# A fifth place for first-layer expert weights, an earlier load of expert 3's, and a swapped operand place, in a fused attention, mixture-of-experts and feed-forward kernel

**Trace summary.** How to read it: one execution, slowest core, us unless ns; L and a number is a source line. 1 busy time by engine, 2 the same in 40 slices (tenths; PEclk the granted TensorE clock), 3 DMA queues, 4 the chain that set the end, 5 groups by cost and what they waited for, 6 DMA issues and landing times.

```text
span 536.6 us, 7349 instructions
## 1 busy us (share of the span) xinstructions
PE 473.0 (88%) x2658; PEld 314.1 (59%) x2658; DVE 306.6 (57%) x500; ACT 306.1 (57%) x465; POOL 128.1 (24%) x83
## 2 busy tenths in 40 slices
PE   5489999999999999999868586677897989998996
PEld 3366676666667666665522122133785868877874
DVE  5255655655565556554452111049999788888840
ACT  2378787878878787777341000017555567666650
POOL 3040303040302103000000000061334445554450
PEclk9999999999999999999989877789899999999998
DMA  9796736896659754800394999920000020002002
GB/s 197 168 202 143 166 90 151 228 297 151 147 125 361 156 127 93 242 8 0 133 420 153 402 395 389 359 100 1 1 0 0 1 78 1 0 0 78 0 1 78
DMA packets 49328, 75.67 MB, mean 141 GB/s; under 512 B 24752, under 2 KB 27696, under 8 KB 48688
## 3 DMA queue, kind: packets, MB, share of 16 engines
q1 hardware_dynamic: 48792, 73.85, 46.8%
q10 hardware_dynamic: 504, 1.39, 1.1%
HBM read 51.45 MB, written 3.15 MB: 102 GB/s over the span
## 4 chain that ended last, share of the span: by engine, by line
PE 74%; DVE 9%; DMA 8%; issue 4%; ACT 3%; POOL 1%; ACTq 0%; DVEq 0%; POOLq 0%
PE unit L300 32%; PE o_acc L300 24%; PE unit L926 13%; DMA w<-in_moe_w 6%; DVE fu L826 2%; PE o_acc L892 2%; DVE g L837 2%; DVE fe L821 1%; PE o_acc L954 1%; PE unit L997 1%; DVE nmax L703 1%; POOL g_lo L521 1%; DMA op<-bit 1%; ACT fe L640 1%; DMA turned<-in_q 1%
## 5 line engine op out<-in xcount | busy, mean ns | idle before, releaser
L703 DVE TENSOR_REDUCE nmax<-unit 128x1 f32<-128x768 f32 x96 | 91.8, 956 | 91.0 <-PE unit L300 90.2
L556 ACT ACTIVATE probs<-unit,shift,keep 128x768 f32<-128x768 f32 x96 | 95.6, 996 | 54.2 <-DVE shift L706 54.2
L300 PE MATMUL unit<-op 128*128 128x512 f32 (+1 forms) x384 | 93.6, 367 | 5.9 <-DMA op<-bit 5.9
L521 POOL TENSOR_TENSOR g_lo<-g,g_hi 128x1024 fp32r<-128x1024 f32 x24 | 73.0, 3040 | 91.4 <-ACT g_hi L647 91.4
L926 PE MATMUL unit<-ident,probs 128*128 128x128 f32 x576 | 83.0, 281 | 4.4 <-ACT probs L556 4.2
L926 PEld LDWEIGHTS unit<-ident,probs 128*128 128x128 f32 x576 | 63.7, 142 | 38.5 <-ACT probs L556 23.0
L565 ACT COPY turned<-unit 128x768 f32<-128x768 f32 x96 | 76.6, 798 | 0.7 <-PE unit L926 0.7
L300 PE MATMUL o_acc<-turned,vn 128*64 128x384 f32 x384 | 72.1, 498 | 0.0
L300 PEld LDWEIGHTS unit<-op 128*128 128x128 f32 x384 | 60.0, 194 | 15.5 <-issue 10.7
L300 PE MATMUL unit<-wo_hi,g_hi 128*128 128x512 f32 x96 | 39.1, 408 | 12.4 <-DVE m_pack L815 5.5
L837 DVE TENSOR_TENSOR g<-fv,fr 128x1024 f32<-128x1024 f32 x24 | 45.8, 1908 | 3.8 <-ACT fr L656 3.8
(11 more groups left out here) (123 smaller groups left out, 605.4 us busy)
## 6 DMA issues: line engine op xcount, KB each, us to landing
w<-in_moe_w SPq DMA_DIRECT2D x16, 2048.0 KB, 11.4
op<-cuts SPq DMA_DIRECT2D x31, 384.0 KB
op<-cuts SPq DMA_DIRECT2D x31, 192.0 KB
w_in_sb<-in_moe_w_in SPq DMA_DIRECT2D x1, 4096.0 KB, 17.9
wo_raw<-in_moe_w_out SPq DMA_DIRECT2D x2, 2048.0 KB, 17.6
vn<-in_v SPq DMA_DIRECT2D x8, 384.0 KB, 3.3
out_x<-stage SPq DMA_DIRECT2D x12, 256.0 KB, 2.4
qn<-in_q SPq DMA_DIRECT2D x14, 192.0 KB, 4.1
```

The lines of the kernel that those rows point to most:

```text
L300: return nc.tensor.matmul(out_, lhsT, rhs, start=start, stop=stop, skip_group_check=True)
L521: gp.tensor_tensor(g_lo[n % 2][:, :], g[n % 2][:, :], g_hi[n % 2][:, :].bitcast(F32), ALU.subtract).then_inc(g_lo_done, 1)
L556: sc.activation(probs[i % 3][:, :], unit("S", i)[:, 0:S], ACT.Exp, bias=shift[:, g % 4, t:t + 1], scale=keep[:, g % 4, t:t + 1], accum_out ...
L703: ve.tensor_reduce(nm, unit("S", i)[:, 0:S], AX.X, ALU.max, negate=True).then_inc(max_done, 1)
```

**Timings so far.**

- median of 3 runs: 533.44 us (531.22, 533.44, 535.92)
- the profiled execution: 538.4 us, its span 536.6 us
- granted clock of PE, mean: 0.959
- busy share of the span: PE 88%, DVE 57%, ACT 57%, POOL 24%
- DMA: 75.67 MB, mean 141 GB/s

**Task.**

```python
def _moe_ref(x, phi, w1, w2):          # x 1536 x 512, phi 512 x 32, w1 8 x 512 x 1024, w2 8 x 1024 x 512
    logits = x @ phi
    d = np.exp(logits - logits.max(0, keepdims=True))
    d /= d.sum(0, keepdims=True) + 1e-09
    slot_input = (d.T @ x).reshape(E, S_per_e, D)     # 8 experts, 4 slots each
    for e in range(E):
        h = np.maximum(slot_input[e] @ w1[e], 0.0)
        slot_out[e] = h @ w2[e]
    c = np.exp(logits - logits.max(1, keepdims=True))
    c /= c.sum(1, keepdims=True) + 1e-09
    return c @ slot_out.reshape(n_slots, D)
```

**Modification.** Four edits. The operand places 0 and 2 now lie in the region of `w_in_sb` and place 1 in the attention region, where place 2 was. Heads 14 and 15 use places 2 and 0, so the attention region holds no operands once the scores of head 13 are done. The load of w1 of expert 3 moves from behind `w_in` to directly behind w1 of expert 2, with a wait for those scores. A fifth w1 place lies in `x_nat`, behind the three small tiles `si_part`, `si_t` and `so_t` (declared earlier in the code, at the same addresses). Expert 4's w1 goes there, and its load waits for `si_done` and is no longer part of the list. Experts 5 and 7 take places 0 and 1 in place of 1 and 0.

```diff
-        op = [sb(f"op{n}", [P, 4, S], F32R, at=e_at if n < 2 else None) for n in range(PLACES)]
+        op = [sb(f"op{n}", [P, 4, S], F32R, at=None if n == 1 else e_at) for n in range(PLACES)]
...
-        w1_sb = [sb(f"w1_{n}", [P, C, F], at=[a]) for n, a in enumerate((ring_at, ring_at + SLOT, att_at, fourth_at))]
+
+        s_at = [x_at[0]]
+        si_part = sb("si_part", [P, DM], at=s_at)
+        si_t = sb("si_t", [P, C, NS], at=s_at)
+        so_t = sb("so_t", [P, C, 4, NS], at=s_at)
+        assert s_at[0] + W1 <= x_at[0] + 4 * 2 * B * T * HALF
+        w1_sb = [sb(f"w1_{n}", [P, C, F], at=[a]) for n, a in enumerate(
+            (ring_at, ring_at + SLOT, att_at, fourth_at, s_at[0]))]
...
-        W1_PLACE, W2_PLACE = (0, 1, 2, 3, 0, 1, 3, 0), (0, 1, 2, 0, 1, 2, 0, 1)
+        W1_PLACE, W2_PLACE = (0, 1, 2, 3, 4, 0, 3, 1), (0, 1, 2, 0, 1, 2, 0, 1)
...
-        w1_in, w2_in = sems("w1_in0 w1_in1 w1_in2 w1_in3"), sems("w2_in0 w2_in1 w2_in2")
+        w1_in, w2_in = sems("w1_in0 w1_in1 w1_in2 w1_in3 w1_in4"), sems("w2_in0 w2_in1 w2_in2")
...
             load_w1(2)
+            sp.wait_ge(keys_done, T * (G - 2))
+            load_w1(3)
 
             sp.wait_ge(normed, G)
             load_w2(2)
             sp.dma_start(w_in_sb[:, :, :], w_in.rearrange("(c p) f -> p c f", p=P)).then_inc(w_in_in, 16)
-            load_w1(3)
-
-            for layer, e in ((1, 4), (1, 5), (2, 3), (2, 4), (1, 6), (2, 5), (1, 7), (2, 6), (2, 7)):
+            sp.wait_ge(si_done, 1)
+            load_w1(4)
+
+            for layer, e in ((1, 5), (2, 3), (2, 4), (1, 6), (2, 5), (1, 7), (2, 6), (2, 7)):
```

More of the change, by code:

```diff
@@ L166, in build_program @@
         sm = sb("sm", [NS, 4 + TOK // 512], at=m_at)
[L167 to L170, removed]
         assert m_at[0] <= third_at, (m_at[0] - third_at)
```

**Estimate beforehand.** The prediction took a queue of nine 2 MB expert-weight loads to bound the expert stage; moving one load out saves 5.0 us, the other parts cost nothing, so 533.44 - 5.0 = 528.4 us, range 524.5 to 531.5.

**Effect.** Change in run time: -0.71%.

| | before | changed |
|---|---|---|
| median of 20 runs | 534.04 us (531.22 to 540.52) | 531.39 us (527.80 to 534.09) |
| ratio, 95% interval | | 0.9929, 0.9906 to 0.9953 |
| profiled execution | 538.4 us, span 536.6 | 528.0 us, span 526.2 |
| granted clock of PE, mean | 0.959 | 0.963 |

The changed kernel is 0.7% faster, 3.8 us by the ratio (2.5 to 5.0 by its interval) and 2.65 us by the medians. 531.39 is inside the forecast's range, but by 0.1 us; it is outside the forecast's own case A (527.4 to 529.4) and inside rival C's 529.4 to 533.4. That is taken up in the part on the prediction. The two profiled executions are 10.4 us apart, far more than the kernels are; where that comes from is a part of what follows.

A forecast was written before the change was run, and what follows sets the result against it.

The forecast's parts named there:

- case A: The forecast itself: expert-stage queue one load shorter, 4.0 to 6.0 us saved, 527.4 to 529.4 us; chance 0.70.
- rival C: Head of the expert-load queue: start gaps or a lagging engine leave 0 to 4 us gain, 529.4 to 533.4; chance 0.14.
- The bound: Expert stage: a queue of nine 2 MB weight loads begun at 290.9, 5.6 us a load, which PE follows.
- The early load of expert 3: During the last two heads: w1 of expert 3 issued at about 222.7, over by 237.5, at no cost to PE.
- the swapped place: Operand places of the heads: only addresses change, same rotation of three places, cost 0.
- Rival D: Last two heads: the early load takes time from PE; no gain from 5.0 us lost, 538.8 at 10.3; chance 0.04.
- The fifth place: Expert 4's w1 leaves the queue, issued at 285.19, landing at 292.6, mostly in idle DMA time; 5.0 us, ends 4.3 and 5.8.
- the head of the queue: First loads, w1 of expert 5 and w2 of expert 3: starts partly hidden, 5.0 us saved between 4.3 and 5.8.
- The loop through PE: Expert stage: does not take over; pair 1's wait falls from 6.2 to about 1 us, products 3.62, second wait over 6.
- Rival B: Wait before pair 3 falls to 2.8 us, inside the clock's fall, last products 3.62; 8.8 us saved, 524.6; chance 0.12.
- The sum: Whole kernel: 5.0 us off the median of 533.44 gives 528.4 us; profiled span 536.6 becomes 531.6.
- A page that spoke against the sum: Skill page's HBM rate of about 358 GB/s: a load worth 5.9 us, kernel time 527.5.

The follow-up runs named there:

- e4: The changed kernel with 1, 5 and 3 idle matmuls ahead of the second-layer products of pairs 1, 2 and 3; ratio to the kernel before 0.9906.
- e7: The changed kernel with 1, 7 and 5 idle matmuls ahead of the second-layer products of pairs 1, 2 and 3; 529.50 us, ratio to before 0.9870.
- e1: The changed kernel with the old operand places and w1 of expert 3 loaded behind w_in again, so the fifth place alone; ratio to before 0.9923.
- e3: The changed kernel without the load of w1 of expert 6, computing with expert 3's weights instead (output wrong); ratio to before 0.9885.
- e2: The kernel before with only the early load of w1 of expert 3 and the swapped operand place; ratio to before 1.0021.
- r4: The kernel before, unchanged, traced a third time; a single execution of 534.23 us.
- r3: The changed kernel, unchanged, traced a third time; a single execution of 528.81 us.
- e6: The kernel before with 5, 7 and 6 idle matmuls ahead of the second-layer products of pairs 1, 2 and 3; 533.60 us, ratio to before 0.9962.
- r1: The changed kernel, unchanged, timed and traced a second time; 532.24 us over 9 runs, ratio to before 0.9937.
- r2: The kernel before, unchanged, traced a second time; a single execution of 537.28 us.

**Why the prediction was right, point by point.**

**The bound.** Right. The expert stage is a queue of loads. Products at 3.62 instead of 5 us left the landings where they were (e4, e7), those of over 6 us made the last one later by under 1 us, and a load removed from the queue moved them (changed, e1, e3).

**The early load of expert 3, the swapped place.** Costed at nothing, and nothing shows: e2 is 1.0021 (0.9989 to 1.0054). The interval alone would allow a loss of up to 2.9 us, but the load went out at 221.8 (I had 222.7), landed at 233.6, and in the windows within heads 14 and 15 PE lost nothing beside it. The prediction's own numbers held that the early load was not needed, with the DMA free at 284.3; e1 shows it. Rival D is out.

**The fifth place: mis-sized.** I took 5.0 us between the ends 4.3 and 5.8. The traces that can be paired say 4.3 (r4 with r3, e6 with e7). The term at fault is the head of the queue: the part of each start that I took to be hidden. The changed kernel's issues of w1 of experts 4 and 5, with the time to landing:

```profile
w<-in_moe_w SPq DMA_DIRECT2D x1, 2048.0 KB, 8.6
...
w<-in_moe_w SPq DMA_DIRECT2D x1, 2048.0 KB, 7.9
```

The second landed at 297.5, 13.6 after the inputs against 18.3 before: 4.7 saved, where I had 5.2 to 5.8. It took 7.9 us from its issue, a load into an empty queue 7.4, although it was issued while its forerunner still had 2.8 us to its landing. The forerunner itself, w1 of expert 4, took 8.6 and not the 7.4 that I had given it, so the second is 5.1 behind it as in a full queue; in r1 the forerunner took 7.3, and the second came 6.0 behind it. Either way about a microsecond is lost around the second's start. In the two windows there the DMA moved 311 and 303 GB/s:

```profile
DMA packets 129, 0.47 MB, mean 311 GB/s; under 512 B 15, under 2 KB 15, under 8 KB 129
...
DMA packets 112, 0.45 MB, mean 303 GB/s; under 512 B 1, under 2 KB 1, under 8 KB 112
```

(289.5 to 291 and 291 to 292.5.) Then w2 of expert 3, issued 2.6 us before the landing of w1 of expert 5, took 8.50, a load into an empty queue 8.4, and left 4.1 of the 4.7. I had taken it that a part of each start would be hidden by the load ahead; nothing measurable was. So the lower end was the value: 296.25 + 8.4 = 304.65, 4.3 saved. This is rival C's place and, in the stage, a small share of its size: C left 0 to 4 us of the gain, and the stage kept 4.3. The times, 3.8 and 3.4 us by the ratios, lie at C's upper end.

**The loop through PE.** Half right. The wait before pair 1 was 2.0 us, not 1, because of that same start, and the clock fell within it: the products took 5.05, not 3.62. For the same reason PE was later at the second wait, which was 5.6 us and not over 6. As the prediction had it, this changed nothing behind it (w2 of expert 5 is set by the queue). But how near the loop was I had not drawn out: outputs 1 + 8.4 came to 316.1 against 321.3 in the sum, a slack of 5.2 with fast products. Measured it is 308.66 + 8.4 = 317.1 against a landing at 320.7, 3.6 and so less than a load, and e3 ran into it.

**Rival B**, a third wait short enough for a full clock: it did not come. The third wait was 4.4, 3.6 and 4.4 us in the three traces of the changed kernel. But B's question was a good one: the 6.3 us between w2 of experts 6 and 7 in the first trace of before were an accident of its slow products, and 5.4 to 5.5 in r2, r4 and two of the three traces of the changed kernel.

**The sum.** 5.0 us was forecast for the execution. The head of the queue takes 0.7 to 0.8 from it, and the paired traces (4.3), e6 with e7 (4.1 and 4.9), the ratios of the changed kernel (3.8 and 3.4) and of e1 (4.1) then agree within their intervals. The median, 531.39, lies 3.0 over my 528.4, more than that term explains. 0.6 of the rest is the level: the 20 times of the kernel before have a median of 534.04 and not 533.44. The ratio puts the changed kernel at 0.9929 x 534.04 = 530.2, 0.4 to 0.5 over what a gain of 4.3 would give, inside its interval. The last 1.2, from 530.2 to the median, have no cause that a run shows; the 20 times run from 527.8 to 534.1. So the mechanism was right and its size nearly so; that the median stayed inside the range, by 0.1 us, was luck. The one reading that doesn't fit is the difference of the two first traces, 10.4 us. It is made of 5.0 in the loads, 1.1 in the last products (6.54 and 5.44), 1.7 in the w_in product, 1.3 behind that, and 1.3 ahead of the inputs (285.19 and 283.85). The second and third of these are the clock's, and so are 0.8 of the first, by the seam. Of the last, 1.0 is there before the last head ends (261.74 and 260.76); it is not the early load's doing, since r1, r3, e3, e4 and e7 have that load and end it at 261.7 to 261.9. The 1.3 behind the w_in product I did not follow.

**A page that spoke against the sum**, in the Trainium skill, "DMA: Bandwidth & Descriptors", section Specifications (about 358 GB/s from HBM for a core), gave 5.9 us for a load, an estimate from its figure. The trace does not agree: the queue of the changed kernel moved 403 GB/s in 303 to 306 (the row in the last section), and a further load in a full queue takes 5.1 to 5.4 us, so the measurement decides, against it.

**What to carry to other kernels.**

Count the loads between the moment when the first one is issued and the moment when the last one is needed. Where they fill that time, moving one of them into an idle stretch ahead of it is worth about one load, less the start of whatever now finds the queue empty or nearly so; freeing the queue earlier still showed no worth. Compare kernels by traces with the same pattern of the clock, or fill the waits in both and see that nothing behind them differs either: one execution each showed 10.4 us here, where the stage's difference is 4.3.

**What the runs showed of the hardware.**

The 2 MB loads that were issued 2.8 and 2.6 us before their forerunners landed were themselves no earlier than loads into an empty queue: 7.9 and 8.5 us after issue against 7.4 and 8.4. The last loads, issued 3.8 to 4.0 us ahead, followed their forerunners by 5.7 to 6.3 us, those issued 5.0 us or more ahead by 5.4 to 5.5. PE's clock fell inside waits of 2.0 us (changed, r1, e3), and not in e6's wait of 3.3 us, which follows idle matmuls (the granted clock is 1.00 over that whole stage). After the wait of 2.0 us it was at its low level for most of the products (they took 5.05 us instead of 3.62):

```profile
303.00:306.00 3.00, 2.46 (x12) 0.43 (x16) 0.00 (x0) 0.00 (x0) 0.00 (x0) 0.51 1.05 403
```

What stays open is why the clock's falls fit one execution better than another; no run here was made for it.
